# Seven products in the expert layer's second half, with sums on GpSimd

### Which function is being tuned?

```python
for e in range(8):                      # dense: all 2304 tokens
    h = np.maximum(x @ w1[e], 0.0)      # w1[e] 512 x 1024
    out += P[:, e:e + 1] * (h @ w2[e])  # w2[e] 1024 x 512; P from 8 Sinkhorn rounds
...
for e in range(8):                      # second mixture: expert_idx = argmax
    mask = expert_idx == e
    out[mask] = gate_w[mask, None] * (np.maximum(x[mask] @ w1b[e], 0.0) @ w2b[e])
```

### What was edited?

The second layer of experts 1 to 7 becomes seven products too, with 12 multiplies of 128x128 by 256 columns in each. Its left operands are made of h: after the ReLU, GpSimd forms four sums (S1 to S4); ScalarE rounds all seven operands to high halves, VectorE makes five of the low halves and GpSimd two (S4, A22). The products accumulate in two banks, and VectorE adds each of the seven, weighted, to the accumulator as it stands in PSUM (the running sum of a chain is added to more than one quadrant as later products join it). The accumulator no longer stays in SBUF: two blocks of it do, and the rest is stored to HBM and loaded again by ScalarE's DMA queue, 512 KB each way per block. The second layer's weights get four sums on GpSimd and seven cuts, as the first layer's; the jobs start at steps 1, 11, 21 and 28 of the 36 of an expert (before: blocks 0, 3, 5, 7, which are steps 0, 12, 20, 28), and the next weight matrix is loaded in two halves. The largest element is spread over the partitions by two small DMAs instead of an all-reduce. HDX goes from 20 to 22. The core of the diff:

```diff
+            return [(n, k, 7, "A", e + 1, 0, 1), (n + 1, k + 7, 7, "A", e + 1, 1, 11),
+                    (n + 2, k + 14, 4, "B", e, 0, 21), (n + 3, k + 18, 4, "B", e, 1, 28)]
...
+        HI_AT = {7: {3: (0,), 4: (1, 2), 6: (3,), 7: (4,), 8: (5,), 9: (6,)}, 4: {3: (0,), 4: (1,), 6: (2, 3)}}
+        LO_AT = {7: {4: (0, 1), 5: (2,), 7: (3,), 8: (4,), 9: (5, 6)}, 4: {4: (0, 1), 6: (2, 3)}}
+        TSUM_AT = {4: (0, 1), 5: (2, 3)}
+        HALF_FREE = {7: (9, 9), 4: (4, 6)}
+        HALF_LEFT = {7: 1, 4: 2}
...
+        ORDER = {0: (1, 5), 1: (6, 2), 2: (7, 3), 3: (4,)}
+        ORDER2 = {0: (1, 2), 1: (6, 5), 2: (7, 3), 3: (4,)}
+        P_TURN = {1: 1, 5: 2, 6: 3, 2: 4, 7: 5, 3: 6, 4: 7}
+        Q_TURN = {1: 1, 2: 2, 6: 3, 5: 4, 7: 5, 3: 6, 4: 7}
...
+        Y2_CHAIN, Y2_CROSSED, Y2_SINGLE = ps[:, 4, 0:256], ps[:, 5, 0:256], ps[:, 5, 256:512]
+        Y2 = {1: Y2_CHAIN, 6: Y2_CHAIN, 7: Y2_CHAIN, 4: Y2_CHAIN, 5: Y2_CROSSED, 3: Y2_CROSSED, 2: Y2_SINGLE}
+        Y2_TO = {1: (0, 0), 2: (0, 0), 5: (1, 1), 6: (0, 1), 7: (1, 1), 3: (0, 1), 4: (1, 0)}
...
+            def spread_most(n):
+
+                sp.wait_ge(wmax_done, n + 1)
+                sp.dma_start(most_dram, wg[:, WP]).then_inc(most_out, 16)
+                sp.wait_ge(most_out, 16 * (n - 1))
+                sp.dma_start(most[:, :], most_dram.partition_broadcast(128)).then_inc(most_in, 16)
+
...
+            def weight_sums(e, m, k, some):
+
+                done = 4 * (2 * (e - 1) + m)
+                for i in some:
+                    dst, p, q, op = QSUMS[m][i]
                     if i != 1:
                         pool.wait_ge(wlo_done, k + (1, None, 2, 3)[i])
                     if i > 0:
-                        pool.wait_ge(wsum_done, 4 * (e - 1) + i)
-                    pool.tensor_tensor(rawq[:, dst[0], :, 512 * dst[1]:512 * dst[1] + 512],
-                                       rawq[:, p[0], :, 512 * p[1]:512 * p[1] + 512],
-                                       rawq[:, q[0], :, 512 * q[1]:512 * q[1] + 512], ALU.subtract).then_inc(wsum_done, 1)
+                        pool.wait_ge(wsum_done, done + i)
+                    pool.tensor_tensor(quarter(m, dst), quarter(m, p), quarter(m, q), op).then_inc(wsum_done, 1)
+
+            def token_sums(n, odd):
+
+                a11, a12, a22 = (sum_of(name, odd) for name in ("A11", "A12", "A22"))
+                s1, s3 = sum_of("S1", odd), sum_of("S3", odd)
+                pool.wait_ge(relu_done, 3 * n + 2)
+                pool.wait_ge(part_read, 4 * n + 4)
+                if due(n):
+                    pool.wait_ge(part_lo, 5 * (n - 1) + HQ_TURN["S1"])
+                pool.tensor_tensor(s1, a22, s3, ALU.add)\
+                    .then_inc(sum_done, 1)
+                pool.wait_ge(sum_done, 4 * n + 1)
+                pool.tensor_tensor(s3, a11, s3, ALU.subtract)\
+                    .then_inc(sum_done, 1)
+                pool.wait_ge(sum_done, 4 * n + 2)
+                pool.wait_ge(part_lo, 5 * n + HQ_TURN["A11"])
+                pool.tensor_tensor(a11, a11, s1, ALU.subtract)\
+                    .then_inc(sum_done, 1)
+                pool.wait_ge(sum_done, 4 * n + 3)
+                pool.wait_ge(part_lo, 5 * n + HQ_TURN["A12"])
+                pool.tensor_tensor(a12, a12, a11, ALU.add)\
+                    .then_inc(sum_done, 1)
+                for name in ("S4", "A22"):
+                    pool.wait_ge(part_hi, 7 * n + HQ_TURN[name])
+                    pool.tensor_tensor(hq[:, HQ[name], 1, :], sum_of(name, odd), hq[:, HQ[name], 0, :], ALU.subtract)\
+                        .then_inc(part_late, 1)
...
+            def product2(e, blk, ub, q, slot):
+
+                n = ub - NB
+                name, k = PRODUCTS2[q]
+                if q == 1:
+                    if blk == 0:
+                        pe.wait_ge(wlo_done, a_pieces(e, 1))
+                    if isinstance(n, int) and n == 0:
+                        pe.wait_ge(yacc_done, NT)
+                    else:
+                        pe.wait_ge(q_read, 7 * n)
+                if q in (5, 6, 7, 3, 4):
+                    pe.wait_ge(q_read, 7 * n + Q_TURN[{5: 2, 6: 1, 7: 6, 3: 5, 4: 7}[q]])
+                if name in ("S4", "A22"):
+                    pe.wait_ge(part_late, 2 * n + (1 if name == "S4" else 2))
+                else:
+                    pe.wait_ge(part_lo, 5 * n + HQ_TURN[name])
+                o = Y2[q]
+                m = 0
+                for c in range(4):
+                    for sh, sw in ((0, 0), (0, 1), (1, 0)):
+                        last = pe.matmul(o, hq[:, HQ[name], sh, 128 * c:128 * c + 128], wq2[slot][:, k, sw, c, :],
+                                         start=(m == 0 and q in (1, 2)), stop=(m == 11), skip_group_check=True)
+                        m += 1
+                last.then_inc(q_done, 1)
+
...
+            def store_acc(blk, ub, odd):
+
+                if isinstance(ub, int) and ub <= NB:
+                    act.wait_ge(yacc_done, BT * ub)
                 else:
-                    todo = {(0, 3): (0, 1), (1, 0): (2, 3)}.get((r, k), ())
-                for g in todo:
-                    cut_hi(job, g, slot)
+                    act.wait_ge(q_read, 7 * (ub - NB))
+                act.dma_start(x1_v[(blk - 1) % NB], acc[:, 1 - odd, :, :]).then_inc(acc_out[1 - odd], 16)
+
+            def load_acc(c, par, blk, odd, final):
+
+                act.wait_ge(acc_out[1 - odd], 16 * (NB * c + (NB * par + blk - 1) // 2 + 1))
+                if final:
+                    act.wait_ge(f_tr, BT * blk)
+                    act.wait_ge(norm_done, BT * blk)
+                act.dma_start(acc[:, 1 - odd, :, :], x1_v[(blk + 1) % NB]).then_inc(acc_in[1 - odd], 16)
+
...
+            def products_read(n, k, odd, behind, ahead, job):
 
                 if k == 0:
-                    read_part(ub, 0, 1, odd)
-                    read_part(ub, 1, 2, odd)
+                    if behind:
+                        relu_chain(n, odd)
+                        high(n, "S1", odd)
+                    if ahead:
+                        read_part(n + 1, 0, 1 - odd)
+                    cuts(*job)
+                    if behind:
+                        high(n, "S3", odd)
+                    if ahead:
+                        read_part(n + 1, 1, 1 - odd)
+                    if behind:
+                        high(n, "S2", odd)
                 if k == 1:
-                    relu_sum(ub, 0, 1, 0, 0, odd)
-                    read_part(ub, 2, 4, odd)
+                    if behind:
+                        high(n, "S4", odd)
+                        high(n, "A22", odd)
+                    if ahead:
+                        read_part(n + 1, 2, 1 - odd)
+                    cuts(*job)
+                    if ahead:
+                        relu_sum(n + 1, "A11", 1 - odd)
+                        high(n + 1, "A11", 1 - odd)
                 if k == 2:
-                    relu_sum(ub, 2, 2, 0, 4, odd)
-                    relu_sum(ub, 1, 3, 1, 4, odd)
+                    cuts(*job)
+                    if ahead:
+                        relu_sum(n + 1, "A22", 1 - odd)
+                        relu_sum(n + 1, "A12", 1 - odd)
+                        high(n + 1, "A12", 1 - odd)
                 if k == 3:
-                    relu_chain(ub, odd)
-                    if more:
-                        load_x((blk + 3) % NB)
+                    cuts(*job)
...
+            def low(n, name, odd):
+
+                dve.wait_ge(part_hi, 7 * n + HQ_TURN[name])
+                dve.scalar_tensor_tensor(out=hq[:, HQ[name], 1, :], in0=sum_of(name, odd), scalar=1.0, in1=hq[:, HQ[name], 0, :],
+                                         op0=ALU.mult, op1=ALU.subtract).then_inc(part_lo, 1)
...
+            def add_product(c, par, blk, q):
+
+                e, odd = 2 * c + par, (par + blk) % 2
+                n = NB * (e - 1) + blk
+                if q == 1:
+                    if blk == 0:
+                        gate_weights(e, par)
+                    dve.wait_ge(acc_in[odd], 16 * (NB * c + (NB * par + blk - NB) // 2 + 1))
+                    if isinstance(e, int) and e == 1:
+                        for tt in range(BT):
+                            j = BT * blk + tt
+                            dve.tensor_scalar(acc[:, odd, tt, :], acc[:, odd, tt, :], P[:, j, 0:1], None, ALU.mult)\
+                               .then_inc(resc_done, 1)
+                        dve.wait_ge(resc_done, BT * blk + BT)
+                if q in (2, 7, 3):
+                    dve.wait_ge(q_read, 7 * n + Q_TURN[{2: 1, 7: 5, 3: 6}[q]])
+                dve.wait_ge(q_done, 7 * n + Q_TURN[q])
+                tt, d = Y2_TO[q]
+                j = BT * blk + tt
+                to = acc[:, odd, tt, 256 * d:256 * d + 256]
+                dve.scalar_tensor_tensor(out=to, in0=Y2[q], scalar=wt[:, j:j + 1], in1=to, op0=ALU.mult, op1=ALU.add)\
+                   .then_inc(q_read, 1)
...
```

(100 more changed lines are left out.)

529 lines of the change are left out of this document (255 added, 274 removed).

### What does the profiler show before the change?

One profiled execution on the slowest core, in us unless ns is written; L12 is line 12 of the kernel. 1 busy time (PEld: TensorE's weight loads), 2 busy tenths in 40 slices (PEclk: granted clock), 3 DMA queues, 4 the chain that ended last, 5 costly groups with the idle time before them and its releaser, 6 DMA issues.

```text
span 2022.7 us, 46297 instructions
## 1 busy us (share of the span) xinstructions
PE 1977.6 (98%) x19498; PEld 1436.0 (71%) x19498; DVE 1208.6 (60%) x1733; ACT 729.2 (36%) x1214; POOL 298.0 (15%) x261
## 2 busy tenths in 40 slices
PE   7999998999999999999999999999999999899998
PEld 6888865667777777767677777677777776577675
DVE  6888866657566555655565565566555555644433
ACT  5666433323333333332333333333333333222221
POOL 0663435202001100200020020002000000221110
PEclk9999999999999999999999999999999999899999
DMA  7233221032333234234322433432245541731700
GB/s 211 62 71 71 96 97 59 24 121 77 112 127 139 80 118 159 90 112 137 122 97 84 165 108 121 139 121 97 82 167 175 219 166 69 301 129 37 285 19 8
DMA packets 122187, 236.39 MB, mean 117 GB/s; under 512 B 62326, under 2 KB 64758, under 8 KB 120704
## 3 DMA queue, kind: packets, MB, share of 16 engines
q1 hardware_dynamic: 107712, 161.46, 23.2%
q10 hardware_dynamic: 10272, 62.53, 9.1%
q0 software_dynamic: 4000, 9.45, 1.4%
HBM read 183.99 MB, written 53.08 MB: 117 GB/s over the span
## 4 chain that ended last, share of the span: by engine, by line
PE 89%; issue 3%; POOL 2%; DVE 2%; DMA 1%; SPq 1%; ACT 1%; POOLq 0%; DVEq 0%
PE ps L896 34%; PE ps L869 29%; PE ps L1062 6%; PE ps L1046 4%; PE ps L773 3%; PE ps L788 3%; PE ps L1048 2%; PE ps L832 2%; PE ps L752 2%; POOL arena L647 1%; POOL arena L641 1%; PE ps L761 1%; DMA arena<-in_moe_w_dram 1%; DMA arena<-in_k_dram 1%; PE ps L737 1%
## 5 line engine op out<-in xcount | busy, mean ns | idle before, releaser
L896 PE MATMUL ps<-arena 128*128 128x512 f16 x3456 | 794.2, 379 | 8.4 <-DVE arena L1573 8.4
L869 PEld LDWEIGHTS ps<-arena 128*128 128x128 f16 x10584 | 613.7, 98 | 62.7 <-issue 2.6
L869 PE MATMUL ps<-arena 128*128 128x128 f16 x10584 | 634.0, 219 | 2.7 <-issue 2.1
L896 PEld LDWEIGHTS ps<-arena 128*128 128x128 f16 x3456 | 328.5, 98 | 350.9 <-DVE arena L1573 8.9
L1199 ACT ACTIVATE arena<-arena 128x512 f16<-128x512 f32 x189 | 119.1, 630 | 505.1 <-DVE arena L1580 505.1
L1467 DVE SCALAR_TENSOR_TENSOR arena<-arena,wsc 128x1024 f16<-128x1024 f32 x145 | 191.6, 1344 | 65.5 <-ACT arena L1126 62.0
L1580 DVE SCALAR_TENSOR_TENSOR arena<-ps,arena 128x512 f32<-128x512 f32 x189 | 130.6, 691 | 142.0 <-PE ps L869 141.8
L581 POOL PARTITION_ALL_REDUCE wm<-wg x32 | 13.0, 408 | 1119.3 <-DVE wg L1444 954.6
L1586 DVE SCALAR_TENSOR_TENSOR arena<-arena 128x512 f16<-128x512 f32 x189 | 134.4, 724 | 51.3 <-ACT arena L1199 46.8
L1444 DVE TENSOR_REDUCE wg<-arena 128x1 f32<-128x1024 f32 x128 | 147.1, 1210 | 29.8 <-DMA arena<-in_moe_w_dram 25.1
L1191 ACT ACTIVATE arena<-ps 128x512 f32<-128x512 f32 x189 | 110.0, 591 | 139.6 <-PE ps L869 139.6
(11 more groups left out here) (219 smaller groups left out, 1899.7 us busy)
## 6 DMA issues: line engine op xcount, KB each, us to landing
arena<-in_moe_w_dram SPq DMA_DIRECT2D x32, 2048.0 KB, 9.2
arena<-x_sums ACTq DMA_DIRECT2D x63, 896.0 KB, 4.9
split_weights<-arena SPq DMA_DIRECT2D x64, 512.0 KB, 3.2
arena<-split_weights SPq DMA_DIRECT2D x8, 4096.0 KB
arena<-in_q_dram SPq DMA_DIRECT2D x16, 288.0 KB, 3.6
arena<-in_k_dram SPq DMA_DIRECT2D x16, 288.0 KB, 3.9
arena<-in_v_dram SPq DMA_DIRECT2D x2, 2304.0 KB, 12.8
x_sums<-arena ACTq DMA_DIRECT2D x3, 1536.0 KB, 5.3
```

The source lines that it names most:

```text
L869: last = pe.matmul(o[:, 128 * a:128 * a + 128], wq[slot][:, k, sw, c, 128 * a:128 * a + 128], xb[:, blk % 3, at:at + 128], start=(a == 0 a ...
L896: last = pe.matmul(ps[:, Y_PS + tt, :], hbuf[:, odd, sh, tt, f, :], w2[slot][:, sw, D * f:D * f + D], start=(f == 0 and (sh, sw) == (0, 0) ...
```

### How fast was the old version?

| what | value |
|---|---|
| median of 3 runs | 2025.34 us |
| the profiled execution, its own time | 2024.73 us |
| its span in the profile | 2022.7 us |
| granted TensorE clock, share of full | 0.989 |
| TensorE busy, whole span | 1977.6 us (98%) |
| VectorE busy | 1208.6 us (60%) |
| ScalarE busy | 729.2 us (36%) |
| GpSimd busy | 298.0 us (15%) |
| 460 to 1000 us: TensorE / VectorE / ScalarE / GpSimd busy of 540 us | 537.90 / 322.07 / 186.45 / 36.78 us |
| DMA, mean over the span | 117 GB/s |
| GpSimd sum of 128x576 f32, one | 1409 ns |
| GpSimd sum of 128x1024 f32 (weights), one | 2641 ns |

### What was expected?

TensorE was taken to set the pace: blocks fall from 19.85 to about 18.7 us, 72 us less over 63 blocks, giving 1953 us; 17 us charged for VectorE's lateness, late weights and small slips makes 1970 us, range 1947 to 2004.

### Did it help?

Run time went up by 16.5%.

The changed kernel takes 2360.39 us (median of 4 runs, 2355.89 to 2361.75) against 2025.06 us before: 1.1653 times as long, interval 1.1632 to 1.1673. It is 335 us slower. Nearly all of that is in experts 1 to 7: from the start of the first second-layer multiply of expert 1 to the start of the last of expert 7 it was 1258.4 us (460 to 1718 us of the span), and is 1584.2 us (+326). What follows, routing and the second mixture, takes 309.9 us where it took 304.8.

A forecast was written before the change was run, and what follows sets the result against it.

The forecast's parts named there:

- TensorE's saving: Second layer of experts 1 to 7: 84 narrower multiplies replace 48, 1.15 us less per block, 72 us over 63 blocks.
- the spread of the maximum: Weight jobs: 16 maxima per expert counted at 1.21 us of VectorE work; no charge for crossing the partitions.
- VectorE's 14.7 us a block: Joins 2.1, low halves 3.7, additions 3.5, maxima and cuts 5.4 us; with scales over 15, some 80% of 18.7 us.
- 2 us at each of these points, one or two of them per expert, 17 us in all: Charge where three steps carry two weight pieces, VectorE 1 to 3 us late, or weights land late; small slips included.
- the clock: TensorE in the long middle of the kernel: taken to stand at 2.4 GHz.
- The rival that the forecast named: New ring doesn't fit in a block: TensorE waits 1.5 us in each of 63, more at weight boundaries; 2050 us; slower 0.10.
- the 1953 us of a TensorE that never waits: Whole kernel's time with 72 us saved over the 63 blocks of experts 1 to 7, were TensorE never to wait.

### Why was the prediction wrong?

The forecast was 1970 us; the kernel takes 2360 us, 335 us more than before. Main cause: VectorE is held up in two ways of about equal weight, and now this reaches TensorE, because five of the second layer's seven products wait for a low half that VectorE makes and five for VectorE to have read an earlier product of the same block. The first hold-up is the wait for the weights' largest element, which two DMAs spread over the partitions: with this wait removed the kernel took 2198.85 us (-162). The second is GpSimd's new work on the tokens (four sums and two low halves per block), which lengthens VectorE's operations beside it and whose results come late: with it cut to 8 of 512 columns the kernel took 2205.45 us (-155). With both it took 2061.43 us (-299).

- Right, but hidden: TensorE's saving. The forecast said 1.15 us less per block of 256 tokens, 18.7 us instead of 19.85. Before, the blocks of experts 1 to 6 take 19.7 us, but for one at the turn of the loop; with both hold-ups removed the undisturbed ones take 18.5 us. The gain of 1.2 us is real, and in the changed kernel it shows in hardly any block: they take 19.6 to 28.4 us (5th to 95th percentile).
- Wrong, the term that was left out: the spread of the maximum. The forecast counted the reductions as VectorE work and charged nothing for the way over the partitions. Two small DMAs in a row take 12 us (8.46 out, 3.67 back in the job shown), VectorE asked about 6 us after the reduction, and it idled 172.2 us in 28 jobs of the stage. Taken away, this wait gave back 162 us. Before the change the maximum was due two steps later as well, by an all-reduce on a GpSimd with nothing urgent behind it; VectorE stood 0.0 us for it in the 14 jobs between 700 and 1300 us. Putting the all-reduce back into the changed kernel gave 2326.37 us, only 34 less: the token sums run on the same engine, and each change from sums to an all-reduce left GpSimd at least 5.5 us without work, and each change back at least 6.6.
- Wrong, a term taken from rows that don't hold any more: VectorE's 14.7 us a block. The durations 0.73 us (low half) and 1.35 us (weight cut) came from a stage in which GpSimd was busy for 6% of the time. Now it is busy for 43% of it (680.70 of 1585 us), and the low halves take 1051 ns on average (313 of them) and the cuts 1722 ns (148): with 691 and 1277 ns undisturbed, that is (1051 - 691) x 313 + (1722 - 1277) x 148 = 179 us more VectorE time; against the forecast's own 0.73 and 1.35 us it is 156 us. In all VectorE was busy for 16.8 us a block (1057.75 over 63); with both hold-ups removed it was 14.2 us (895.68 over 63), so the forecast's sum was sound for an undisturbed VectorE. Additions, joins and maxima kept their durations. With the token work cut down, six idle sums per block on GpSimd, awaited by nobody, in 53 of the 63 blocks, made the kernel 75 us slower; in part they also held up sums of the weights queued behind them.
- Wrong in size: "2 us at each of these points, one or two of them per expert, 17 us in all". The forecast meant the places where three steps in a row carry two weight pieces and the next weights land late. Late weights cost VectorE 24.5 us of idle time in the changed kernel's stage, but 25.1 us in the kernel before, so they are no new cost there. What is new is that VectorE's slips are no longer absorbed: an addition in its queue frees the PSUM bank of a following product, and its delays reach TensorE. In the stage TensorE waited 167.0 us for low halves, 41.8 for joins and 35.0 for additions.
- Not counted: the clock. TensorE's granted clock was 1.00 in the stage before and 0.92 in it after. TensorE stood 4.63 us for a low half until 907.55 us; in the window from 906.9 to 910.3 us the clock was 0.50, which is 1.2 GHz, and had been 0.98 in the one before (window, busy us by engine, then the clock):

```profile
900.00:906.90 6.90, 2.92 (x51) 2.73 (x48) 6.90 (x5) 3.59 (x7) 5.92 (x4) 0.98 0.68 189
906.90:910.30 3.40, 2.75 (x13) 1.94 (x14) 1.59 (x3) 1.75 (x3) 0.05 (x1) 0.50 1.06 411
```

  Here the wait comes first and the lower clock follows; with both hold-ups removed the stage's clock was 0.99. This agrees with the Trainium skill, "TensorE: Matmul & The Clock Gate", Part 1, by which the gate goes by how busy the array has been.
- The rival that the forecast named, a ring of reads, sums and halves too slow for a block (1.5 us of waiting in each, 2050 us), was of the right kind, but it named neither the spread of the maximum nor the lengthening. Its size was off too: the mean block grew by 5.2 us (326 over 63), where 1.5 us of waiting less 1.15 us saved would have been 0.35.

What stays open: the 155 us of GpSimd's token work are VectorE's lengthened operations and the lateness of the sums together, and no run separates the two. In the changed kernel's stage ScalarE, which rounds the sums, waited 140.8 us for the first of them alone; with the work cut to 8 columns it was 70.8 us. And with both hold-ups removed the kernel still takes 108 us more than the 1953 us of a TensorE that never waits. There VectorE stands 64.9 us for weights that land late and 39.8 us for the accumulator on its way through HBM, but no run removed these.

### What carries over to other kernels?

Before work moves onto a slower helper engine, ask what the busy engine does beside it: durations read from rows hold only for the neighbours they were read with, and VectorE's low halves, with two SBUF operands, took 2.4 times as long on average when wholly beside GpSimd's work (1632 against 691 ns), while operations with an operand in PSUM, or with one operand, took no longer. A value that makes a round trip through HBM should be waited for only where nothing urgent stands behind it in the same queue; 12 us for 128 numbers is longer than two steps here (9.8 us of an undisturbed block before). Where GpSimd alternates between two kinds of work, the changes have to be counted too: here at least 12 us for each all-reduce put between sums. And a resource at 98% is not a reason to take 7% of its work away at the price of a ring with no slack: first write down the time from each product to the one that waits for its reading, with all that the queue between them carries.

### What was unexpected of the hardware?

- A store of 128 single f32 elements, one per partition, took 8.46 us to land, more than a load of 1024 KB (7.1 us median); the broadcast load behind it 3.67 us (2.8 to 5.5 over 30). From the issue of the store to that of the load, which waits for it, it was 7.1 to 12.0 us in the 30 jobs. In the job shown the store's 4-byte packets had all started on record within 1.1 us of its issue, so the packets' own time does not fill the rest; no run here shows what does. The Trainium skill, "DMA: Bandwidth & Descriptors", section "Anatomy of one DMA — SWDGE (gpsimd) path", gives about 2.0 us of fixed cost per DMA, for DMAs issued by GpSimd. These two were issued by SyncE, and here the load took about twice and the store about four times that.
- GpSimd's all-reduce of 128x4 elements stands in the profile with 0.39 us, but between sums it took GpSimd 13.3 us from the ready maxima to the next sum. The time lies in the changes of kind, behind pairs of MODIFY_POOL_CONFIG records: 5.45 us ahead of the all-reduce, 6.90 us ahead of the sum. All-reduces that follow one another, 22 of 28 in the kernel before, have none.
- The lengthening by GpSimd is sharp by kind of operand: 50 low halves wholly beside GpSimd's work averaged 1632 ns against 691, 146 additions with PSUM as one operand 476 against 478.
